# Expert 0's first token tile multiplied while the last tokens are still being routed

### What is the reference?

```python
B, H, S, D = 2, 8, 768, 64          # attention; proj has 6 hash bits
q_bucket = sum((q @ proj > 0) * powers); k_bucket = sum((k @ proj > 0) * powers)
scores = where(q_bucket == k_bucket, q @ k.T / sqrt(D), -1e9)
attn_out = softmax(scores) @ v
x = attn_out.transpose(0, 2, 1, 3).reshape(1536, 512)

logits = x @ w_gate                 # 8 experts
e = argmax(logits); gate_w = softmax(logits)[e]
pos = how many earlier tokens chose e; keep = pos < 384      # the capacity
h = relu(x @ w1[e])                 # 512 -> 1024
out = gate_w * (h @ w2[e]) if keep else 0                    # 1024 -> 512
```

### What was edited?

- The dispatch buffer gets one more tile of 128 rows. Expert 0's first tile now holds only tokens of batch 0, and its tokens of batch 1 are moved to start at its second tile (`first_shift`). The overflow test goes by the shifted counts.
- Expert 0's weights are split during the last pair, w1 with the low part on GpSimd, and its first tile is loaded after batch 0's scatters into a buffer of its own.
- Its products are cut into pieces between the last transposes, value products, tails and position matmuls. For expert 0 the tokens and not the weights are the stationary operand of the first product, so the hidden rows are transposed before the second product. The second tile follows in the same way after the last scatter; the warm-up matmuls are gone.
- For the last half tail, the gate products come ahead of the transposes and go to another PSUM bank. The logits of the batch's first three pairs are summed ahead of the tails. A group's row numbers take fewer VectorE operations.

```diff
-    SLOTS = E * CP
+    SLOTS = E * CP + P
...
+            sp.wait_ge(s.parts_h0, (PAIRS - 1) * PARTS)
+            sp.wait_ge(s.parts_h1, (PAIRS - 1) * PARTS)
             sp.wait_ge(s.masks_h0, (PAIRS - 1) * MASKS0)
             sp.wait_ge(s.masks_h1, (PAIRS - 1) * MASKS1)
-            sp.wait_ge(s.pv_done, PAIRS * 2 - 2)
+            sp.wait_ge(s.scores_ready, (PAIRS - 1) * TILES)
             sp.dma_start(w2_raw[:], w2_rows[:, 0, :, :]).then_inc(s.w2_loaded, 16)
+            sp.wait_ge(s.x0_scattered, 16 * NT // B)
+            sp.dma_start(slot_first[:], slot_rows[:, 0, :]).then_inc(s.first_slot_loaded, 16)
...
-            sp.wait_ge(s.x_scattered, 16 * NT)
-            load_slots(0)
-            with sp.Fori(1, E) as e:
+            sp.wait_ge(s.w1_lo_ready, FT)
+            sp.dma_start(w1_raw[:], w1_rows[:, 1, :, :]).then_inc(s.w1_loaded, 16)
+            sp.wait_ge(s.x_scattered, 16 * NT // B)
+            sp.dma_start(slots[:, 1, :], slot_rows[:, 1, :]).then_inc(s.slots_loaded, 16)
+            sp.wait_ge(s.w2_lo_ready, FT)
+            sp.dma_start(w2_raw[:], w2_rows[:, 1, :, :]).then_inc(s.w2_loaded, 16)
+            sp.wait_ge(s.slots_T, ST)
+            sp.wait_ge(s.meta_ready, 1)
+            load_slots(1)
...
+            def first_w1_low(c):
+                gp.wait_ge(s.w1_hi_ready, c + 1)
+                cols = slice(c * P, (c + 1) * P)
+                gp.tensor_tensor(w1_lo[:, :, cols], w1_raw[:, :, cols], w1_hi[:, :, cols].bitcast(fp32),
+                                 ALU.subtract).then_inc(s.w1_lo_ready, 1)
+            gp.wait_ge(s.zeroed, 32 * (PAIRS - 2) + 16)
+            gp.wait_ge(s.parts_h0, (PAIRS - 1) * PARTS)
+            gp.wait_ge(s.parts_h1, (PAIRS - 1) * PARTS)
+            dispatch_half(0)
+            dispatch_half(1)
+            for c in range(FT):
+                gp.wait_ge(s.bias_ready, (PAIRS - 1) * TILES + min(c + 8, TILES))
+                first_w1_low(c)
+            for u in range(2, 2 * B):
                 dispatch_half(u)
-            def scatter(e, first=False):
+            gp.memset(pool_mark[:], 0.0).then_inc(s.rows_issued, 1)
...
+                    if weights and t < FT:
+                        first_w1_high(t)
+                    elif weights:
+                        first_w2_high(t - FT)
...
+            def first_slots_high(st):
+                act.wait_ge(s.slots_T, st + 1)
+                act.activation(xd_hi[:, :, st * P:(st + 1) * P], prep_ps.rearrange("p (c m) -> p c m", c=KC),
+                               ACT.Copy).then_inc(s.xd_hi_ready, 1)
+            def first_relu(st, half):
+                act.wait_ge(s.h_ready, (st * 2 + half + 1) * (KC // ST))
+                if st > 0:
+                    act.wait_ge(s.first_hT, st * 2 - 1 + half)
+                act.activation(h_tok[:, half * DM:(half + 1) * DM], h_ps[half], ACT.Relu).then_inc(s.first_relu, 1)
+            def first_h_high(st, half):
+                act.wait_ge(s.first_hT, st * 2 + half + 1)
+                act.activation(h_hi[:, half * KC:(half + 1) * KC, st * P:(st + 1) * P],
+                               pT_ps[half].rearrange("p (c m) -> p c m", c=KC), ACT.Copy).then_inc(s.h_hi_ready, KC // ST)
             pT1_copy(PAIRS - 1, TILES - 2, True)
+            first_slots_high(0)
             pT1_copy(PAIRS - 1, TILES - 1, True)
             xT_copy(PAIRS - 1, 0)
+            for c in range(TILES - FT, FT):
+                first_w2_high(c)
             gate_exps(2 * B - 2)
             xT_copy(PAIRS - 1, 1)
-            def w1_high(e, first=False):
+            gate_exps(2 * B - 1)
+            for st in range(ST):
+                if st > 0:
+                    first_slots_high(st)
+                for half in range(2):
+                    first_relu(st, half)
+                for half in range(2):
+                    first_h_high(st, half)
...
+                parts = (last_part[:, :, tiles].rearrange("p x j e -> p j e x") if b == B - 1 else
+                         logit_h[:, b * PB:(b + 1) * PB, :, tiles].rearrange("p a h j e -> p j e (a h)"))
+                chain(ve.tensor_reduce(logit[:, t], parts, AX.X, ALU.add))
...
+                ve.wait_ge(s.exps_done, u + 1)
+                ve.scalar_tensor_tensor(row_e[:, t], top_e[:, t], float(CP), token_less[:, t], ALU.mult, ALU.add)
+                chain(ve.tensor_reduce(gate_sum[:, t], expd[:, t], AX.X, ALU.add))
+                ve.scalar_tensor_tensor(row_x[:, t], onehot[:, t, 0], first_shift[:, 0:1] if u // 2 else -float(P),
+                                        row_e[:, t], ALU.mult, ALU.add)
                 ve.wait_ge(s.pos_ready, u + 1)
                 chain(ve.tensor_tensor(pos_e[:, t], pos_ps[u][:, 0:JH * E].rearrange("p (t e) -> p t e", e=E),
                                        onehot[:, t], ALU.mult))
-                ve.tensor_scalar(row_e[:, t], top_e[:, t], float(E), float(CP), ALU.add, ALU.mult)
+                ve.tensor_scalar(gate_eps[:, t], gate_sum[:, t], EPS, None, ALU.add)
                 chain(ve.tensor_reduce(pos[:, t], pos_e[:, t], AX.X, ALU.add))
-                ve.wait_ge(s.exps_done, u + 1)
-                ve.tensor_reduce(gate_sum[:, t], expd[:, t], AX.X, ALU.add)
-                ve.tensor_tensor(row_e[:, t], row_e[:, t], spare_row[:, t], ALU.subtract)
-                chain(ve.tensor_scalar(keep[:, t], pos[:, t], float(capacity), None, ALU.is_lt))
-                ve.tensor_scalar(gate_eps[:, t], gate_sum[:, t], EPS, None, ALU.add)
-                chain(ve.tensor_tensor(row_f[:, t], row_e[:, t], pos[:, t], ALU.add))
+                chain(ve.tensor_tensor(row_x[:, t], row_x[:, t], pos[:, t], ALU.add))
                 ve.reciprocal(x_tok[:, t, DM + 1:ROW].rearrange("p t c -> p (t c)"), gate_eps[:, t])
-                ve.tensor_copy(x_tok[:, t, DM:DM + 1].rearrange("p t c -> p (t c)").bitcast(u32), tok_id[:, t])
-                chain(ve.tensor_tensor(row_f[:, t], row_f[:, t], keep[:, t], ALU.mult))
+                chain(ve.scalar_tensor_tensor(row_f[:, t], pos[:, t], float(capacity), row_x[:, t], ALU.is_lt, ALU.mult))
                 ve.tensor_tensor(row_u[:, t], row_f[:, t], spare_row[:, t], ALU.add).then_inc(s.rows_ready, 1)
+                if u == 1:
+                    chain(ve.tensor_scalar(first_shift[:], pos_ps[u][:, JH * E:JH * E + 1], -1.0, -float(P),
+                                           ALU.mult, ALU.max))
...
+            def last_parts():
+                chain(ve.tensor_reduce(last_part[:, 0], logit_h[:, PAIRS - PB:PAIRS - 1]
+                                       .rearrange("p a h j e -> p j e (a h)"), AX.X, ALU.add))
+            def last_tail(half):
+                i, tiles = PAIRS - 1, slice(half * JH, (half + 1) * JH)
+                inv = inv_sum[:, i, tiles, :]
+                if half == 0:
+                    ve.wait_ge(s.tail_ps, i * 2 + 1)
+                    ve.wait_ge(s.sums_ready, i * 2 + 2)
+                else:
+                    ve.wait_ge(s.gates_ps, 1)
+                gates = (prep_ps[:, HALF:HALF + JH * 2 * E], pT_ps[1][:, 0:JH * 2 * E])[half]
+                ve.tensor_tensor(
+                    last_part[:, 1:3, tiles, :].rearrange("p h j e -> p j h e"),
+                    gates.rearrange("p (j h e) -> p j h e", j=JH, h=2),
+                    inv[:, :, :, None].broadcast_to([P, JH, 2, E]), ALU.mult).then_inc(s.logits_read, 1)
+                route_expert(2 * B - 2 + half)
+                ve.wait_ge(s.tail_ps, i * 2 + half + 1)
+                x_rows(i, half, inv)
+                ve.wait_ge(s.tail_read, i * 2 + half + 1)
+                route_rows(2 * B - 2 + half)
...
             pT0_copy(PAIRS - 1, TILES - 2, True)
+            first_slots_low(0)
             pT0_copy(PAIRS - 1, TILES - 1, True)
             sums(PAIRS - 1, 1)
-            tail(PAIRS - 1, 0, meanwhile=lambda: route_expert(2 * B - 2))
-            ve.wait_ge(s.tail_read, PAIRS * 2 - 1)
-            route_rows(2 * B - 2)
-            tail(PAIRS - 1, 1, meanwhile=lambda: route_expert(2 * B - 1))
-            ve.wait_ge(s.tail_read, PAIRS * 2)
-            route_rows(2 * B - 1)
+            for c in range(5):
+                first_w2_low(c)
+            last_parts()
+            last_tail(0)
+            last_tail(1)
             totals()
-            ve.wait_ge(s.parts_h0, (PAIRS - 1) * PARTS)
-            ve.wait_ge(s.parts_h1, (PAIRS - 1) * PARTS)
-            ve.wait_ge(s.masks_h0, (PAIRS - 1) * MASKS0)
-            ve.wait_ge(s.masks_h1, (PAIRS - 1) * MASKS1)
-            w1_low(0)
-            def scale_y(e, st, first=False):
+            for half in range(2):
+                first_h_low(0, half)
+            ve.wait_ge(s.rows_issued, 1)
+            for c in range(5, FT):
+                first_w2_low(c)
+            def scale_first():
+                ve.wait_ge(s.y_ready, 1)
+                ve.tensor_scalar(y_out[:, 0, :], y_ps[0], slot_first[:, DM + 1:ROW], None,
+                                 ALU.mult).then_inc(s.y_scaled, 1)
```

(156 more changed lines are left out.)

101 lines of the change are left out of this document (61 added, 40 removed).

### Where does the old version spend its time?

One profiled execution on the slowest core, in us unless ns is written; L12 is line 12 of the kernel. 1 busy time (PEld: TensorE's weight loads), 2 busy tenths in 40 slices (PEclk: granted clock), 3 DMA queues, 4 the chain that ended last, 5 costly groups with the idle time before them and its releaser, 6 DMA issues.

```text
span 477.9 us, 8670 instructions
## 1 busy us (share of the span) xinstructions
PE 452.7 (95%) x2922; PEld 352.2 (74%) x2923; DVE 339.9 (71%) x705; ACT 266.2 (56%) x556; POOL 69.2 (14%) x82
## 2 busy tenths in 40 slices
PE   5889999999999999989998689999999999999995
PEld 3566677677777677657665349898989898989894
DVE  4986877878778777797874746676767686868551
ACT  4866757657566576565754415464646463737340
POOL 7400202002020020110220320000101101010101
PEclk9999999999999999999999879999999999999999
DMA  6676377766776699546551171939392929393400
GB/s 132 134 155 158 75 152 229 165 151 183 167 232 145 144 348 199 169 94 150 194 190 67 68 252 77 308 123 339 94 349 85 361 76 353 90 343 102 158 4 30
DMA packets 58387, 81.82 MB, mean 171 GB/s; under 512 B 29319, under 2 KB 32375, under 8 KB 58360
## 3 DMA queue, kind: packets, MB, share of 16 engines
q1 hardware_dynamic: 54264, 74.77, 54.6%
q0 software_dynamic: 2240, 6.31, 3.4%
q10 hardware_dynamic: 1856, 0.40, 0.4%
HBM read 47.24 MB, written 16.81 MB: 134 GB/s over the span
## 4 chain that ended last, share of the span: by engine, by line
PE 83%; DVE 6%; DMA 3%; SPq 3%; ACT 1%; issue 1%; POOL 1%; POOLq 0%; ACTq 0%; DVEq 0%
PE score_ps L1118 19%; PE score_ps L1133 19%; PE pv_ps L995 13%; PE score_ps L967 13%; PE pT_ps L980 12%; SPq L269 2%; DVE one_negmax L685 2%; PE prep_ps L909 2%; PE prep_ps L1012 1%; PE pT_ps L1103 1%; PE prep_ps L1013 1%; DVE split L652 1%; PE prep_ps L930 1%; DVE probsT L698 1%; SPq L273 1%
## 5 line engine op out<-in xcount | busy, mean ns | idle before, releaser
L685 DVE TENSOR_REDUCE one_negmax<-score_ps 128x1 f32<-128x768 f32 x96 | 91.3, 951 | 18.3 <-PE score_ps L967 17.9
L491 ACT ACTIVATE probs<-score_ps,exp_coef 128x768 f32<-128x768 f32 x96 | 95.5, 994 | 4.8 <-DVE exp_coef L688 3.9
L503 ACT ACTIVATE probsT<-pT_ps 128x384 f32<-128x384 f32 x96 | 47.4, 493 | 83.0 <-PE pT_ps L980 82.7
L980 PEld LDWEIGHTS pT_ps<-ident,probs 128*128 128x128 f32 x576 | 64.5, 140 | 35.1 <-issue 24.9
L980 PE MATMUL pT_ps<-ident,probs 128*128 128x128 f32 x576 | 81.2, 277 | 5.1 <-DVE probsT L698 5.0
L995 PE MATMUL pv_ps<-probsT,v_in 128*64 128x384 f32 x384 | 72.5, 499 | 0.7 <-ACT xT_half L511 0.7
L698 DVE COPY probsT<-pT_ps 128x384 f32<-128x384 f32 x96 | 53.2, 554 | 21.8 <-PE pT_ps L980 20.6
L967 PE MATMUL score_ps<-hi_mask 128*128 128x384 f32 x192 | 57.6, 381 | 2.6 <-ACT probs L491 0.8
L588 ACT ACTIVATE w_hi<-w_raw 128x512 fp32r<-128x512 f32 x64 | 39.9, 624 | 35.1 <-PE score_ps L1133 35.1
L410 POOL TENSOR_TENSOR whole<-split 128x384 f32<-128x384 f32 x28 | 28.1, 1002 | 167.3 <-DVE split L652 167.3
L1133 PE MATMUL score_ps<-w_hi,h_hi 128*128 128x512 f32 x128 | 51.0, 399 | 0.0
(11 more groups left out here) (129 smaller groups left out, 621.4 us busy)
## 6 DMA issues: line engine op xcount, KB each, us to landing
w_raw<-in_moe_w SPq DMA_DIRECT2D x16, 2048.0 KB, 8.5
lo_hi<-split SPq DMA_DIRECT2D x29, 384.0 KB, 7.0
dispatch<-zero_row SPq DMA_DIRECT2D x6, 1028.0 KB, 6.1
hi_mask<-split SPq DMA_DIRECT2D x14, 384.0 KB, 6.9
slots<-dispatch SPq DMA_DIRECT2D x8, 514.0 KB, 3.7
q_in<-in_q SPq DMA_DIRECT2D x32, 96.0 KB, 3.1
v_in<-in_v SPq DMA_DIRECT2D x8, 384.0 KB, 3.4
out_moe<-zero_row SPq DMA_DIRECT2D x6, 512.0 KB, 6.3
```

The lines of the kernel that those rows point to most:

```text
L491: act.activation(probs[:, t % NP, :].rearrange("p (a c) -> p a c", a=2), score_ps[t % 2][:, :, 0:HALF], ACT.Exp, bias=exp_coef[:, t, 1:2], ...
L503: act.activation(probsT[:, j // JH, h, JH:J, (j % JH) * P:(j % JH + 1) * P], pT_ps[1][:, 0:HALF].rearrange("p (a c) -> p a c", a=JH), ACT. ...
L685: ve.tensor_reduce(one_negmax[:, t, 1:2], score_ps[t % 2][:, :, 0:HALF], AX.XY, ALU.max, negate=True).then_inc(s.max_done, 1)
L980: last = pe.transpose(pT_ps[bank_n][:, a * P:(a + 1) * P], probs[:, t % NP, kt * P:(kt + 1) * P], ident[:])
```

### What were the times without the change?

| what | us |
|---|---|
| median of 3 runs (lowest, highest) | 478.17 (477.1, 478.22) |
| the profiled execution, its own time | 479.79 |
| its span in the trace | 477.9 |
| TensorE matmul busy | 452.7 |
| VectorE busy | 339.9 |
| ScalarE busy | 266.2 |
| GpSimd busy | 69.2 |
| TensorE's granted clock, 255 to 267 us | 1.00 of full speed |
| the same, 272.8 to 284 us | 0.74 |
| the same, 284 to 298 us | 0.88 |
| the same, 298 to 310 us and later stretches up to 375 | 1.00 |

### What was predicted before the run?

TensorE bounds the kernel except in the changed stretch. 285.3 + 5.6 + 1.7 + 5.6 + 0.9 = 299.1, plus 1.5 and 0.9, starts expert 1 at about 301.5 us, 8.5 earlier: 469.7 us, range 466.5 to 473.5.

### Faster or slower?

Faster: a run takes 2.3% less time than it did.

The changed kernel takes 466.61 us, the median of four runs (466.2 to 468.3), against 478.2 us before (477.1 to 478.3). The medians differ by 11.6 us. The ratio over all runs is 0.9769, with a 95% interval of 0.9747 to 0.9791: 2.3% faster.

The account below looks back on a forecast made before the run.

Parts of the forecast that it names:

- The routing chain: Last tokens' routing on VectorE: early work costs 1.5 to 2 us, shorter routing returns some 1; last index write about 273.5.
- The same scatter and load: After the last index write, scatter and slot load take as long as before; second tile on TensorE at about 284 us.
- The reduced clock: TensorE after the idle gap before the second tile: 1.5 us added for a slower clock.
- Expert 1's splits: Expert 1's weight splits, with only one second product to hide under: 0.9 us added.
- Splits in the last pair: Weight splits of some 0.55 us fit ScalarE's waits of 0.86 us each before its probability copies.
- The way to the slower side: Expert 0 gets over 128 second-batch tokens, needing an overflow tile, some 30 us: 500 us; slower given 0.07.
- the second tile's own work: Expert 0's second tile: products 5.6 us each, turning hidden rows 1.7, then expert 1's slot transposes 0.9.

### Why was the prediction right, and where its sizes were off?

The time before was 478.2 us and the forecast 469.7, with a range of 466.5 to 473.5. The measured 466.61 lies at the lower edge of that range. The direction and the mechanism held, and the gain was taken too small: 8.5 us against 11.6. That the time fell inside the range, by 0.1 us, is partly luck: in the two traces expert 1 starts 12.85 us earlier, and the range allowed 11.7.

**The main cause.** Expert 0's first tile was multiplied in time that TensorE had spent waiting for the scatters and the slot load. The stretch from expert 0's first product after the last scatter to expert 1's first product shrank from 25.00 us (285.00 to 310.00) to 13.96 us (284.30 to 298.26), which is 11.04 us. With all of the first tile's products held until the second tile was loaded, and the rest of the change kept, the kernel took 480.22 us and nothing of the gain was left. With only that tile's second product held, it took 474.48 us. I had said that the tile's work fits before the second tile arrives, and it did, with 0.40 us to spare.

**The routing chain.** I had said that early work would push the last index write back by 1.5 to 2 us and shorter routing would return 1 us. Both were smaller, and the write came 0.34 us later, counted from the first score product (257.73 against 257.39 us). Two delays can be told apart. ScalarE's last copy of the attention result started 0.84 us later (252.59 against 251.75), and it started at 252.59 as well when all of the first tile's products were held back. So this delay does not come from the products. Of the 0.84 us, 0.60 are there when the value products behind the last probability transposes start (260.73 - 16.26 = 244.47 against 259.02 - 15.15 = 243.87). The last score products were 0.12 us late already, and the rest came at these transposes. ScalarE split weights ahead of its next-to-last probability copy, which therefore came 0.64 us later, and TensorE waited for that copy:

```profile
259.19 0.63 ACT L581 ACTIVATE w_hi<-w_raw 128x512 fp32r<-128x512 f32 x1
...
260.25 0.55 PE L1139 MATMUL pT_ps<-ident,probs 128*128 128x128 f32 x3 [0.26 <-ACT probsT L562]
```

The other 0.24 us come while the third group is routed, behind VectorE's splits and its early sum, and were not traced to one of them. The products themselves cost 0.08 us: with all of them held back, the write came at 257.65.

From that copy to the last index write the changed kernel took 5.14 us instead of 5.64. Of these 0.50 us, 0.24 are the shorter sum of the logits, and 0.14 lie between the copy and that sum, where the gate products now come ahead of the transposes. Only 0.12 are left for the row operations, as the stretch from the expert counts to the last index write shows, 2.20 us before and 2.08 after:

```profile
270.34 0.18 DVE L759 TENSOR_REDUCE count_p<-onehot 128x8 bf16<-128x24 bf16 x1
```

```profile
271.91 0.18 DVE L855 TENSOR_REDUCE count_p<-onehot 128x8 bf16<-128x24 bf16 x1
```

With the gate products and the sum put back as they were, the write came 0.30 us later and the kernel took 466.9 us.

**The same scatter and load.** I had taken both over from the kernel before, and this step failed in size. From the last index write to the issue of the slot load it took 6.11 instead of 6.76 us. The three scatter issues took 0.96 us each where two of them had taken 1.30 and 1.50, which is 0.88 us, and 0.24 us were lost behind them. From the issue of the load to the first transpose it took 2.86 instead of 3.81 us. One tile was loaded and not two, and two variants of the changed kernel had 2.86 and 2.94 us for the same load. But with all of the first tile's products held back it took 4.11 us, so that the size of the load is not shown to be the cause. Together this gave 1.6 us that the sum did not have. The scatter issues are no main cause: in that same run each of the last three took 0.96 us, and the gain was gone.

**The reduced clock.** I had added 1.5 us for it, and it did not happen. TensorE was busy 4.95 of the 5 us from 267 to 272 and 4.75 of the next 5, and the granted clock stayed at 1.00 (2.4 GHz) through pauses of 0.4 to 0.7 us. Before, it had been busy 1.43 of the 5 us from 267 to 272 and was at 0.50 (1.2 GHz) for the next 5. The Trainium skill, "TensorE: Matmul & The Clock Gate", Part 1, says that half rate is the idle state and that activity releases it; the trace agrees, with 0.50 after the idle stretch and 1.00 where the products were. The price is known from both sides: with two more warm-up products in the old kernel's gap, its first product took 11.41 instead of 12.93 us. With a gap of 6.12 us put into the changed kernel, the 24 matmuls behind it took 8.29 instead of 6.50 us, at 0.63 us each at first. The traces so put some 1.5 of the 11.04 us on the clock and 9.5 on the moved work. The time did not confirm the 1.5: with these two warm-up products the old kernel took 478.5 us, against 478.07 without them in the same round, with an interval of some 1 us to each side.

**Expert 1's splits.** I had added 0.9 us, as they had only one second product to hide under. They needed nothing: ScalarE split w1 from 292.09 on, 4.26 us, and expert 1's first product followed tile 1's last matmul without a pause at 298.26. Turning the hidden rows took 1.44 us (290.00 to 291.44) and not 1.7. The second tile's first product took 5.70 us (284.30 to 290.00), and its second product with expert 1's slot transposes 6.82 (291.44 to 298.26), where I had 5.6 and 6.5.

**Splits in the last pair.** I had said that ScalarE's waits before its copies have room for them. This held as far as the last score products, which moved by 0.12 us. Behind them it failed once, at the split that pushed a copy back by 0.64 us.

**The way to the slower side.** I had given 500 us if expert 0 got over 128 tokens in the second batch, from 30 us for one overflow tile. No run shows what such a tile costs. The trace has 16 output scatters, two for each expert, and no overflow tile, so this did not occur with these tokens. It stays a condition of the layout.

Summed from the first score product, the gain is 11.04 + 0.55 + 0.95 + 0.65 - 0.34 = 12.85 us. That is 4.35 us more than the forecast had: 0.6 from the routing chain, 1.6 from the scatters and the load, 1.5 from the clock and 0.9 from expert 1's splits, less some 0.2 for the second tile's own work. The spans of the two profiled executions differ by 11.5 us and not by 12.85, since the changed one started 1.11 us later (16.26 against 15.15), which is described below, and took 0.24 us longer from expert 1 on.

### What carries over to other kernels?

When an engine fills a wait with warm-up work, look for real work whose inputs do not depend on the end of that wait. Here it was one tile that only earlier tokens can fill, and making it independent took a change of the layout in memory. Pieces of three to nine matmuls between the steps of a latency chain cost that chain next to nothing (0.08 us for 24 matmuls). They did delay a step: the position matmuls started 0.68 us behind the start of the expert counts, and 0.24 with the products held back. VectorE had other work in that time, a copy of token rows and three small operations, so that its next step of the chain came 1.12 and 1.10 us behind the counts. The pieces also kept the clock at 2.4 GHz from 267 to 277 us, where with the products held back it was granted 0.73 and then 0.58 of full speed. To price it, count from a common mark inside the trace and not from its start.

### What did the runs show of the hardware?

**The start varies.** The first score product came at 15.15 us in the kernel before, at 16.26 in the changed one, and at 14.63 to 14.65 in three variants of the changed one. The kernel before with two more warm-up products later on had 16.26 as well. The kernel before and its variant have the same code at the start and still differ by 1.11 us. The changed kernel and its variants differ from it in a few operations there, and among themselves they start up to 1.6 us apart. A visible part is one run of 16 matmuls, 2.79 us in the two executions that started at 16.26 and 1.50 us in the other four. The first is the kernel before, the second the changed kernel:

```profile
10.95 1.50 PE L919 MATMUL prep_ps<-split,proj_w 128*32 128x384 f32 x16 [1.40 <-DVE split L652]
```

```profile
11.51 2.79 PE L1078 MATMUL prep_ps<-split,proj_w 128*32 128x384 f32 x16 [1.26 <-DVE split L747]
```

The granted clock in the records is 1.00 in both. Why these matmuls took nearly twice as long stays open. It is worth over 1 us, more than the 0.08 and 0.30 us measured for two parts of the change.

**Scatter issues were slower beside VectorE.** While VectorE subtracted one SBUF tensor from another, an indirect scatter took GpSimd 1.30 and 1.50 us to issue (three of them 1.31, 1.50 and 1.50 in the variant of the kernel before). This is the subtraction, from 272.77 to 277.72 us:

```profile
272.77 4.95 DVE L731 TENSOR_TENSOR w_lo<-w_raw,w_hi 128x512 fp32r<-128x512 f32 x8
```

In the changed kernel that work waits until the scatters are issued, and each of the last three took 0.96 us, as they did in its three variants. The Trainium skill, "GPSIMD Engine Reference", section 8 on key points, says that the two engines share their SBUF interfaces and contend when a VectorE instruction has two SBUF inputs. The trace fits this with one exception, the third issue in the kernel before, which took 0.96 us beside the same subtraction. It was not isolated by a run of its own.
